# A three-layer float32 kernel on one core: VectorE's order within a group, and the order of the weight splits

**Profiler page.** The page is one execution under the profiler, slowest core; times in us unless marked ns, Lnnn a source line. Parts: engine busy times, 40 slices in busy tenths (PEclk is TensorE's granted clock), DMA queues, the critical chain, the costliest instruction groups (busy, mean ns, idle before and its releaser), DMA issues.

```text
span 1036.1 us, 13634 instructions
## 1 busy us (share of the span) xinstructions
PE 1026.4 (99%) x4640; PEld 862.8 (83%) x4640; DVE 784.3 (76%) x1203; ACT 668.6 (65%) x1125; POOL 148.9 (14%) x173
## 2 busy tenths in 40 slices
PE   9999999999999999999999999999999999999997
PEld 8978788888888888888998878888888888888997
DVE  6888977877877877777877787777787787787765
ACT  7877666666766666666667666665665665565654
POOL 4579400000000000100166720000000000000000
PEclk9999999999999999999999999999999999999999
DMA  9821101000101101111012201011003003100101
GB/s 338 265 78 41 42 21 45 17 11 31 41 1 41 36 1 41 31 41 41 1 41 83 87 1 42 1 43 40 1 1 81 1 1 77 41 1 1 41 1 36
DMA packets 71718, 46.24 MB, mean 45 GB/s; under 512 B 51424, under 2 KB 60896, under 8 KB 71648
## 3 DMA queue, kind: packets, MB, share of 16 engines
q1 hardware_dynamic: 69792, 44.91, 14.6%
q10 hardware_dynamic: 1856, 0.46, 0.2%
HBM read 33.03 MB, written 12.32 MB: 44 GB/s over the span
## 4 chain that ended last, share of the span: by engine, by line
PE 96%; DVE 2%; ACT 1%; issue 1%; DMA 0%; POOL 0%; SPq 0%; DVEq 0%; ACTq 0%; POOLq 0%
PE acc L589 16%; PE acc L593 16%; PE acc L590 16%; PE bank_bc L566 8%; PE bank_bc L568 8%; PE bank_bc L567 8%; PE bank_a L567 4%; PE bank_a L568 4%; PE bank_a L566 4%; PE acc L521 4%; PE bank_e L568 2%; PE bank_e L566 2%; PE bank_e L567 2%; DVE gated_lo L1040 1%; DVE xr L899 0%
## 5 line engine op out<-in xcount | busy, mean ns | idle before, releaser
L1040 DVE TENSOR_TENSOR gated_lo<-gated,gated_hi 128x512 fp32r<-128x512 f32 (+1 forms) x384 | 270.5, 706 | 115.3 <-ACT gated_hi L798 114.8
L593 PE MATMUL acc<-gated_lo,wo_hi 128*128 128x512 f32 (+1 forms) x768 | 295.9, 385 | 0.6 <-DVE gated_lo L1040 0.6
L589 PE MATMUL acc<-gated_hi,wo_lo 128*128 128x512 f32 (+1 forms) x768 | 296.0, 385 | 0.0
L590 PE MATMUL acc<-gated_hi,wo_hi 128*128 128x512 f32 (+1 forms) x768 | 295.8, 385 | 0.0
L798 ACT ACTIVATE gated_hi<-gated 128x512 fp32r<-128x512 f32 (+1 forms) x384 | 236.1, 616 | 31.0 <-PE acc L593 26.9
L593 PEld LDWEIGHTS acc<-gated_lo,wo_hi 128*128 128x128 f32 x768 | 144.2, 188 | 28.4 <-DVE gated_lo L1040 1.4
L589 PEld LDWEIGHTS acc<-gated_hi,wo_lo 128*128 128x128 f32 x768 | 144.2, 188 | 27.3 <-ACT gated_hi L798 0.2
L590 PEld LDWEIGHTS acc<-gated_hi,wo_hi 128*128 128x128 f32 x768 | 144.2, 188 | 26.7
L566 PE MATMUL bank_bc<-xs_hi,wi_hi 128*128 128x512 f32 (+1 forms) x384 | 149.4, 389 | 1.8 <-DVE bank_bc L1052 1.2
L567 PE MATMUL bank_bc<-xs_lo,wi_hi 128*128 128x512 f32 (+1 forms) x384 | 148.0, 385 | 0.0
L568 PE MATMUL bank_bc<-xs_hi,wi_lo 128*128 128x512 f32 (+1 forms) x384 | 148.0, 385 | 0.0
(11 more groups left out here) (129 smaller groups left out, 1346.6 us busy)
## 6 DMA issues: line engine op xcount, KB each, us to landing
qk<-q_dram SPq DMA_DIRECT2D x23, 256.0 KB, 7.5
qk<-k_dram SPq DMA_DIRECT2D x23, 256.0 KB, 8.1
v_raw<-v_dram SPq DMA_DIRECT2D x40, 128.0 KB, 3.1
y_dram<-y_sb SPq DMA_DIRECT2D x10, 512.0 KB, 2.6
xr<-y_dram SPq DMA_DIRECT2D x10, 512.0 KB, 4.9
out_dram<-out_sb SPq DMA_DIRECT2D x40, 128.0 KB, 2.8
w_in_raw<-w_in_dram SPq DMA_DIRECT2D x4, 512.0 KB, 5.8
w_out_raw<-w_out_dram SPq DMA_DIRECT2D x1, 2048.0 KB, 8.2
```

Source lines behind the costliest of these rows:

```text
L589: nc.tensor.matmul(to, wo_lo[:, f, cols], gated_hi[:, tile, 0:n], start=(upper and g == 0), stop=False)
L590: nc.tensor.matmul(to, wo_hi[:, f, cols], gated_hi[:, tile, 0:n], start=False, stop=False)
L593: mm = nc.tensor.matmul(to, wo_hi[:, f, cols], gated_lo[:, tile, 0:n], start=False, stop=(not upper and g == GROUPS - 1))
L1040: nc.vector.tensor_tensor(gated_lo[:, tile, 0:n], gated[:, tile, 0:n], gated_hi[:, tile, 0:n].bitcast(F32), ALU.subtract) \
```

**Starting point.**

| | before |
|---|---|
| median of 3 runs | 1038.38 us |
| profiled execution | 1037.87 us |
| its span in the trace | 1036.1 us |
| granted TensorE clock | 0.999 |
| PE busy | 1026.4 us (99%) |
| VectorE (DVE) busy | 784.3 us (76%) |
| ScalarE (ACT) busy | 668.6 us (65%) |
| GpSimd (POOL) busy | 148.9 us (14%) |
| chain that ended last | PE 96%, DVE 2%, ACT 1%, issue 1% |

**Computes.**

```python
qn = q / (np.linalg.norm(q, axis=1, keepdims=True) + 1e-06)
kn = k / (np.linalg.norm(k, axis=1, keepdims=True) + 1e-06)
s = kn.transpose(0, 2, 1) @ qn / tau          # 256 x 256
a = softmax(s)                                # rows, max taken off first
x = v @ a                                     # 6016 x 256
h = x @ moe_w_in;  x = (h * np.clip(h + 3.0, 0.0, 6.0) / 6.0) @ moe_w_out
h = np.maximum(x @ moe2_w_in, 0.0)
out = (h * h) @ moe2_w_out                    # 6016 x 256
```

**Change tried.** In each group VectorE's seed of bank_c comes ahead of `aside(G, 0)` instead of behind it. Its sum for h22 and the gate of C11 come ahead of `aside(G, 1)`, and the low part of C22 moves from behind the seed to behind `add_22`. In the first layer GpSimd makes the low parts of w_in's eighths 2 and 3 two w_out splits later, and ScalarE makes the high part of eighth 2 in group 1 (instead of group 0) and of eighths 3 to 7 one place later each. In the second layer GpSimd combines an eighth just before the low part of the eighth ahead of it.

```diff
@@ -422,13 +422,13 @@
             combine_w1(1)
             split_wo1(0)
             split_wo1(1)
-            wi1_low(2)
             split_wo1(2)
             split_wo1(3)
+            wi1_low(2)
             combine_w1(2)
-            wi1_low(3)
             split_wo1(4)
             split_wo1(5)
+            wi1_low(3)
             wi1_low(4)
             split_wo1(6)
             split_wo1(7)
@@ -468,13 +468,12 @@
                                         ALU.subtract).then_inc(wo_lo_ready, 1)
 
             combine_w2(0)
-            combine_w2(1)
             for u in range(GROUPS):
                 for at_ in (2 * u, 2 * u + 1):
                     split_wo2(at_)
+                if u + 1 < GROUPS:
+                    combine_w2(u + 1)
                 wi_low(wu[u % 2], GROUPS + u, GROUPS - 2 + u + 1)
-                if u + 2 < GROUPS:
-                    combine_w2(u + 2)
 
         @block.tensor
         def _(pe):
@@ -804,10 +803,10 @@
                 if s == 0:
                     if k == 0:
                         read_fold(3)
-                    if k in (1, 2):
-                        split_wi1(k + 1)
-                    if 4 <= k < 8:
-                        split_wi1(k)
+                    if k == 2:
+                        split_wi1(2)
+                    if 4 <= k < 9:
+                        split_wi1(k - 1)
                 if 0 < s <= PAIRS:
                     if k == 0:
                         stage_y(s - 1, 0)
@@ -1086,18 +1085,17 @@
                         split_gated(C12, 0)
                     gate(C22, G - 1)
                     split_gated(C21, G - 1)
+                seed_u4(G)
                 aside(G, 0)
-                seed_u4(G)
-                if G > 0:
-                    split_gated(C22, G - 1)
-                aside(G, 1)
                 if G == 0:
                     gate(C11, G)
                 add_22(G)
                 if G == 0:
                     split_gated(C11, G)
                 else:
+                    split_gated(C22, G - 1)
                     gate(C11, G)
+                aside(G, 1)
                 aside(G, 2)
                 if last:
                     turn_out(s - 1, 0, 0)
```

**Estimate beforehand.** The prediction took TensorE, busy for 99% of the span, as the bound. Of about 5.5 us of its waits for VectorE's sums, 3 us would be recovered: 1038.4 - 3.0 = 1035.4 us, range 1033.0 to 1038.4 us.

**Effect.** The kernel now needs 0.97% more time.

The changed kernel takes 1049.22 us (median of 5 runs, 1047.88 to 1050.47) beside 1038.39 us for the kernel before: a ratio of 1.0097, with a 95% interval of 1.0082 to 1.0112. It is 10.8 us slower. The profiled execution has a span of 1047.4 us, against 1036.1 us.

A forecast was written before the change was run, and what follows sets the result against it.

The forecast's parts named there:

- In the second layer GpSimd uses time in which it stood waiting for a load, and is done about 3 us sooner.: Second layer's weight splits: GpSimd's reordered work fits into its load waits, ending about 3 us sooner.
- never stands idle, so VectorE's order costs nothing there: Outside both layers' weight-split stretches: TensorE has no idle time, so reordering VectorE's work costs nothing.
- most of a group until TensorE needs: Each group: moved x combinations and C22's low part (about 0.7 us) have some 10 us before TensorE needs them.
- The waits for VectorE's sums: Few groups where TensorE waits for bank_c's seed or h22's sum: about 5.5 us together, 3 us taken as recovered.
- A stop of VectorE for GpSimd's last split of the first layer: After first-layer splits: GpSimd's last w_out low part ends near 118 us; VectorE may stand up to 2 us.
- The strongest case for the other side: VectorE's stop and late C22 low parts each pass about 2 us to TensorE, only 2 us recovered: 1040.5 us.

**Why the prediction was wrong.**

The prediction was 1035.4 us, 3 us faster; the kernel took 1049.22 us, 10.8 us slower (1038.39 before). The main cause of the slowdown is the second layer's weight splits: with GpSimd's combinations there moved and nothing else, the kernel took 1045.44 us beside 1039.17, 6.3 us slower; and the changed kernel with its load of w_out's rows issued sooner took 1041.49 us. The lesser cause is VectorE's order: alone it took 1041.97 us, 2.8 us slower. The two together are 9.1 us of 10.8; in the order alone 1.3 us are won back in the splits' stretch, which the changed kernel does not show.

- **"In the second layer GpSimd uses time in which it stood waiting for a load, and is done about 3 us sooner."** This step failed, and it is the one that matters; the sum put it at no cost. GpSimd was done 8.3 us later (609.73 us in place of 601.44 us). The step took w_out's rows for already there. Their load is issued by the same engine that first waits for a low part of w_in and then issues the next eighth, so in every round the load started only when GpSimd had nothing else to do: 33.2 us of waits in six rounds, 8.9 us the longest, where the kernel before waited 19.6 us for w_in and only 3.3 us for w_out. In the kernel before the combination of an eighth stood a round ahead of its use; now ScalarE came to its high part with the combination not made, stood for it up to 6.88 us, and everything behind it in its line stood too. TensorE was idle for 3.52 us at one place and soon after ran at half the clock (0.53 granted) for 3.4 us. With the load issued as soon as its buffer was free, ScalarE waited for no combination, and the stretch lost nothing.
- **Outside the weight-split stretches TensorE "never stands idle, so VectorE's order costs nothing there".** That it never stood idle was right for the kernel before, and the conclusion was wrong: no idle time means only that the old order met its dates, not by how much. In the changed kernel the groups fell behind by some 0.4 us once in most steps, 1.6 us in steps 2 to 5 and 2.8 us from the end of the second layer's splits to the last group.
- **The moved work has "most of a group until TensorE needs" it.** This looked at TensorE as the only reader. ScalarE reads the first combination of the next x in the same group, at once. At 180.00 us in place of 177.91 us it came too late, and ScalarE stood 2.59 us with its ramps and the seed of bank_b behind it. With VectorE's order alone and ScalarE's high parts moved half a group later, the order cost nothing (1038.28 us beside 1039.17, ratio 0.9987 to 1.0006). By the Trainium skill, "TensorE: Matmul & The Clock Gate", section "Architectural detail: the array is 16× 32×32, not 1× 128×128", the queues of ScalarE and VectorE are strictly first in, first out. The trace agrees: the ramp at 181.32 us followed the high part that had waited, while the kernel before had made it at 180.09 us.
- **The waits for VectorE's sums, 5.5 us of which 3 would be recovered.** The mechanism was right and the size too large. The 5.5 us were counted at the weight loads (3.7 us for the seed of bank_c, 1.9 us for the h22 sum), but the matmuls behind them waited only 1.2 us and 0.2 us. With the new order alone the loads' waits fell to 1.1 us and to nothing, and the end of the groups came only 0.3 us sooner in the first step and 1.3 us sooner in the splits of the second layer, about 1.6 us in all.
- **A stop of VectorE for GpSimd's last split of the first layer.** GpSimd's last low part of w_out ended at 118.88 us, about as was said (near 118), after 1.56 us and 1.26 us of waits for ScalarE. VectorE's first low part of the next step began at 119.41 us with no wait before it. No loss is seen from these splits: the changed kernel with the early load ends 2.85 us behind the kernel before, and the new order of VectorE alone 2.89 us behind.
- **The strongest case for the other side** was put at 1040.5 us, from VectorE's stop and from late low parts of C22. It named neither of the two mechanisms, and the range ended at 1038.4 us, 10.8 us below the result.

**What to carry to other kernels.**

Before an operation is moved later on an engine with idle time, list every engine that waits for its result, not only the bottleneck, and what stands behind that wait in the waiting engine's line: here a combination 2 us later cost ScalarE 2.6 us and TensorE 0.4 us, with VectorE busy for only 76% of the span. When work is reordered around a buffer that is reloaded, write out the round as one chain (who frees it, which engine issues the load and what that engine waits for first): an engine waiting for load A may be the very time in which load B lands. Work made one round ahead is slack, and a trace in which nobody waits for it does not show that it can be given up. And price a wait at the matmul, not at its weight load: here the loads waited 5.6 us for VectorE's sums and the matmuls 1.4 us.

**What the runs showed of the hardware.**

- After a TensorE idle time of 3.52 us the granted clock was 0.94 for the next 1.9 us and then 0.53 for 3.4 us; in the kernel with GpSimd's combinations alone moved, an idle time of 2.08 us was followed by 0.54 for 3.7 us. Other weight-load waits of up to 1.2 us in the changed kernel left it at 1.00. The first slow stretch cost about 1.6 us on top of the wait.
- VectorE's combination of two SBUF operands took 1.22 and 1.23 us at 105.64 and 114.21 us, while GpSimd was working, and 0.69 us at 177.91 us with GpSimd idle; the seed, which reads one operand from PSUM, took 0.68 us at 115.36 us, again with GpSimd working. The Trainium skill, "GPSIMD Engine Reference", section "Key points", says that GpSimd shares its SBUF interfaces with VectorE and that they contend where a VectorE instruction has two SBUF inputs. These rows agree. VectorE is not the one that pays each time: its low part at 113.60 us, also of two SBUF operands, took 0.69 us, and GpSimd's low part beside it (113.72 us) 1.17 us in place of 0.74. So the same order can cost more while weights are being split than in the steady steps.
